# A feed-forward run-up with the output weights cut in eighths, block copies bank by bank, and products that nobody reads

### What is the reference?

```python
x = attention(q, k, v)            # hash-bucket mask, (1536, 512) after the heads are joined
logits = x @ phi                  # mixture of 8 experts with 4 slots each
d = softmax(logits, axis=0); slot_input = d.T @ x
slot_out[e] = relu(slot_input[e] @ w1[e]) @ w2[e]
x = softmax(logits, axis=1) @ slot_out
h = x @ w_in                      # (1536, 512) @ (512, 2048)
sp = where(h > 20, h, log1p(exp(minimum(h, 20))))
g = h * tanh(sp)
out = g @ w_out                   # (1536, 2048) @ (2048, 512)
```

### What was edited?

The cuts of w_out go by eighths instead of quarters: two high cuts stay on GpSimd, six go to ScalarE, and VectorE's eight low cuts stand one in each step of the run-up. In the first eight steps TensorE issues `output` ahead of `hidden`. The output banks are filled, waited for, copied and stored in the order 0, 2, 1, 3, and the last unit of all finishes one bank after the other. VectorE copies its banks ahead of the gate product. The slots' input copy stands ahead of the softmax exponential on ScalarE, and the first four token tiles of the dispatch weights go in a bank and a copy of their own. TensorE gets 5 and 3 transposes and 12 matmuls whose results nobody reads.

```diff
-        m_psum = [banks[n] for n in (4, 5, 7, 6)]
+        OUT_ORDER = (0, 2, 1, 3)
+        m_psum = [out_psum[o] for o in OUT_ORDER]
+        HI_BY_POOL = 2
+        def wo_eighth(tiles, n):
+            return tiles[n // 4][:, 2 * (n % 4):2 * (n % 4) + 2, :]
...
+            for t in range(NSB):
+                for o in OUT_ORDER:
+                    n = 4 * t + o
+                    sp.wait_ge(out_by_act if o < 2 else out_by_dve, 2 * t + o % 2 + 1)
...
-            for n in range(4):
-                if n == 2:
-                    pool.wait_ge(so_done, E // 2)
-                pool.wait_ge(wo_in[n], 16)
-                f = slice(4 * (n % 2), 4 * (n % 2) + 4)
-                gp.tensor_scalar(wo_hi[n // 2][:, f, :], wo_raw[n // 2][:, f, :], 1.0, 0.0, ALU.mult, ALU.add
-                                 ).then_inc(wo_hi_cut, 1)
+            pool.wait_ge(wo_in[0], 16)
+            for n in range(HI_BY_POOL):
+                gp.tensor_scalar(wo_eighth(wo_hi, n), wo_eighth(wo_raw, n), 1.0, 0.0, ALU.mult, ALU.add
+                                 ).then_inc(wo_hi_by_pool, 1)
...
+            act.wait_ge(sit_done, 1)
+            sc.copy(si_t[:, :, :].rearrange("p c s -> p (c s)"), banks[6][:, 0:C * NS]).then_inc(sit_copied, 1)
             act.wait_ge(c_max_done, 1)
             sc.activation(cn[:, :, :], cn[:, :, :], ACT.Exp).then_inc(c_exp_done, 1)
-            act.wait_ge(sit_done, 1)
-            sc.copy(si_t[:, :, :].rearrange("p c s -> p (c s)"), banks[6][:, 0:C * NS]).then_inc(sit_copied, 1)
...
+            def cut_w_out_high(n):
+                act.wait_ge(wo_in[n // 2], 16)
+                sc.copy(wo_eighth(wo_hi, n), wo_eighth(wo_raw, n)).then_inc(wo_hi_by_act, 1)
             copy_parts(0)
             copy_parts(1)
             copy_high(0)
-            copy_parts(2)
             copy_high(1)
 
             def ff_step(j, u):
-                if first(j) and u == 1:
-                    exponent(0, 1)
-                    copy_parts(3)
-                    copy_high(2)
-                    invert(0, 0)
-                    copy_high(3)
-                    return
-                if first(j) and u == 2:
-                    cut_high(0, 0)
-                    exponent(0, 2)
-                    invert(0, 1)
+                if first(j) and 1 <= u < NUN:
+                    if u >= 2:
+                        cut_high(0, u - 2)
+                    exponent(0, u)
+                    if u >= HI_BY_POOL:
+                        cut_w_out_high(u)
+                    if u == 1:
+                        copy_parts(2)
+                        copy_parts(3)
+                    invert(0, u - 1)
+                    if u == 1:
+                        copy_high(2)
+                        copy_high(3)
...
+                        if last_unit(t, n):
+                            act.wait_ge(bank_done, 2 * o + 1)
+                        else:
+                            act.wait_ge(out_done, nth(t, NUN, n))
...
-            ve.tensor_copy(dn[:, :, :].rearrange("p n s -> p (n s)"), banks[6][:, 0:NT * NS]).then_inc(dn_done, 1)
+            ve.tensor_copy(dn[:, 0:4, :].rearrange("p n s -> p (n s)"), banks[5][:, 0:P]).then_inc(dn_done, 1)
+            dve.wait_ge(d_transposed, 2)
+            ve.tensor_copy(dn[:, 4:NT, :].rearrange("p n s -> p (n s)"), banks[6][:, P:LT * P]).then_inc(dn_done, 1)
...
-                dve.wait_ge(wo_hi_cut, n + 1)
-                f = slice(4 * (n % 2), 4 * (n % 2) + 4)
-                ve.tensor_tensor(wo_lo[n // 2][:, f, :], wo_raw[n // 2][:, f, :],
-                                 wo_hi[n // 2][:, f, :].bitcast(F32), ALU.subtract).then_inc(wo_lo_cut, 1)
+                if n < HI_BY_POOL:
+                    dve.wait_ge(wo_hi_by_pool, n + 1)
+                else:
+                    dve.wait_ge(wo_hi_by_act, n - HI_BY_POOL + 1)
+                ve.tensor_tensor(wo_eighth(wo_lo, n), wo_eighth(wo_raw, n), wo_eighth(wo_hi, n).bitcast(F32),
+                                 ALU.subtract).then_inc(wo_lo_cut, 1)
...
-                if first(j) and u == 0:
-                    pack_m(0)
-                    pack_m(1)
-                if first(j) and u in (1, 2, 3):
+                if first(j) and u < NUN:
+                    if u == 0:
+                        pack_m(0)
+                        pack_m(1)
+                    else:
+                        cut_w_out(u - 1)
+                        activated(0, u - 1)
+                    cap(0, u)
                     if u == 1:
                         pack_m(2)
-                    cap(0, u)
-                    activated(0, u - 1)
-                    if u == 1:
                         pack_m(3)
                     products(0, u)
-                    if u == 2:
-                        cut_w_out(1)
+                    if u == NUN - 1:
+                        cut_w_out(u)
                     return
                 at = lagged(j, u, 0, NUN)
                 if at:
                     cap(*at)
                     products(*at)
-                if first(j) and u == 0:
-                    cut_w_out(0)
+                at = lagged(j, u, 3, NUN)
+                if at and at[1] == NUN - 1:
+                    t, n = at
+                    for o in range(2, 4):
+                        if last_unit(t, n):
+                            dve.wait_ge(bank_done, 2 * (o - 2) + 2)
+                        else:
+                            dve.wait_ge(out_done, nth(t, NUN, n))
+                        ve.tensor_copy(stage_rows(t, o), out_psum[o]).then_inc(out_by_dve, 1)
                 at = lagged(j, u, 1, NUN)
                 if at:
                     activated(*at)
-                if first(j) and u in (4, 5):
-                    cut_w_out(u - 2)
-                at = lagged(j, u, 3, NUN)
-                if at and at[1] == NUN - 1:
-                    t, n = at
-                    dve.wait_ge(out_done, nth(t, NUN, n))
-                    for o in range(2, 4):
-                        ve.tensor_copy(stage_rows(t, o), out_psum[o]).then_inc(out_by_dve, 1)
...
+            def unread_turns(count):
+                for n in range(count):
+                    nc.tensor.transpose(m_psum[2][:, P * (n % 4):P * (n % 4) + P], ident[:, :], ident[:, :])
+            unread_turns(5)
             pe.wait_ge(so_copied, 1)
             for c in range(C):
                 ins = mm(banks[6][:, c * NS:(c + 1) * NS], so_part[:, c * P:(c + 1) * P],
                          sel_so[:, :, :, :].rearrange("p n e s -> p (n e s)"), True)
             ins.then_inc(sot_done, 1)
+            unread_turns(3)
...
+            def unread(count):
+                for _ in range(count):
+                    mm(m_psum[0], m_pack[:, 0:P], c_cols(0), True)
...
-                if first(t) and n % 2 == 0:
-                    pe.wait_ge(wo_lo_cut, n // 2 + 1)
-                if n == 0 and first(t):
-                    pe.wait_ge(m_packed, 4)
-                if n == 0 and not first(t):
-                    pe.wait_ge(out_by_act, 2 * t)
-                    pe.wait_ge(out_by_dve, 2 * t)
+                if first(t):
+                    pe.wait_ge(wo_lo_cut, n + 1)
+                def token_tile(f, o):
+                    return slice(f * 512 + o * P, f * 512 + (o + 1) * P)
+                def by_high(f, o):
+                    w = 2 * n + f
+                    start = n == 0 and f == 0
+                    mm(out_psum[o], g_hi[n % 2][:, token_tile(f, o)], wo_hi[w // 8][:, w % 8, :], start, False)
+                    mm(out_psum[o], g_hi[n % 2][:, token_tile(f, o)], wo_lo[w // 8][:, w % 8, :], False, False)
+                def by_low(f, o, stop):
+                    w = 2 * n + f
+                    return mm(out_psum[o], g_lo[n % 2][:, token_tile(f, o)], wo_hi[w // 8][:, w % 8, :], False, stop)
+                if last_unit(t, n):
+                    pe.wait_ge(g_lo_done, nth(t, NUN, n))
+                    for o in OUT_ORDER:
+                        for f in range(2):
+                            by_high(f, o)
+                        for f in range(2):
+                            ins = by_low(f, o, f == 1)
+                        ins.then_inc(bank_done, 1)
+                    return
                 for f in range(2):
-                    for o in range(4):
-                        a = slice(f * 512 + o * P, f * 512 + (o + 1) * P)
-                        w = 2 * n + f
-                        start = n == 0 and f == 0
-                        mm(out_psum[o], g_hi[n % 2][:, a], wo_hi[w // 8][:, w % 8, :], start, False)
-                        mm(out_psum[o], g_hi[n % 2][:, a], wo_lo[w // 8][:, w % 8, :], False, False)
+                    for o in OUT_ORDER:
+                        if n == 0 and f == 0 and first(t):
+                            pe.wait_ge(m_packed, OUT_ORDER.index(o) + 1)
+                        elif n == 0 and f == 0:
+                            pe.wait_ge(out_by_act if o < 2 else out_by_dve, nth(t, 2, o % 2 - 2))
```

(56 more changed lines are left out.)

### What does the profiler show before the change?

How to read it: one execution, slowest core, us unless ns; L and a number is a source line. 1 busy time by engine, 2 the same in 40 slices (tenths; PEclk the granted TensorE clock), 3 DMA queues, 4 the chain that set the end, 5 groups by cost and what they waited for, 6 DMA issues and landing times.

```text
span 492.7 us, 7308 instructions
## 1 busy us (share of the span) xinstructions
PE 444.7 (90%) x2631; PEld 303.2 (62%) x2631; DVE 306.6 (62%) x505; ACT 302.9 (61%) x462; POOL 128.3 (26%) x87
## 2 busy tenths in 40 slices
PE   4569999999999999999998899919979799989995
PEld 3447676666666767667654332307858588868884
DVE  5255655656565555665546421399999988896841
ACT  3377778787878877777853100536538757674740
POOL 2050404013030310300000000183425635553560
PEclk9899999999999999999999999867999999989999
DMA  9798965689675988578558799930000200020002
GB/s 197 157 190 171 197 139 120 142 316 222 133 161 112 378 171 247 135 172 302 172 187 326 247 401 388 385 117 1 0 0 1 85 1 0 0 85 0 0 0 85
DMA packets 50943, 75.66 MB, mean 154 GB/s; under 512 B 24832, under 2 KB 27776, under 8 KB 50816
## 3 DMA queue, kind: packets, MB, share of 16 engines
q1 hardware_dynamic: 50408, 73.85, 52.4%
q10 hardware_dynamic: 504, 1.39, 1.2%
HBM read 51.45 MB, written 3.15 MB: 111 GB/s over the span
## 4 chain that ended last, share of the span: by engine, by line
PE 70%; DVE 15%; issue 5%; ACT 5%; SPq 2%; DMA 2%; ACTq 1%; DVEq 0%
PE unit L339 30%; PE o_acc L339 23%; PE unit L1058 12%; DVE g L943 3%; DVE fe L924 3%; DVE fu L932 2%; DVE nmax L787 2%; PE o_acc L1024 2%; ACT fr L714 1%; DVE wo_lo L911 1%; PE unit L1130 1%; ACT fr L716 1%; DMA op<-bit 1%; PE o_acc L1086 1%; DMA turned<-in_q 1%
## 5 line engine op out<-in xcount | busy, mean ns | idle before, releaser
L787 DVE TENSOR_REDUCE nmax<-unit 128x1 f32<-128x768 f32 x96 | 91.8, 956 | 87.6 <-PE unit L339 86.7
L613 ACT ACTIVATE probs<-unit,shift,keep 128x768 f32<-128x768 f32 x96 | 95.5, 995 | 53.2 <-DVE shift L790 53.2
L339 PE MATMUL unit<-op 128*128 128x512 f32 (+1 forms) x384 | 92.7, 364 | 4.0 <-DMA op<-bit 4.0
L578 POOL TENSOR_TENSOR g_lo<-g,g_hi 128x1024 fp32r<-128x1024 f32 x24 | 72.3, 3011 | 78.7 <-ACT g_hi L707 78.7
L1058 PE MATMUL unit<-ident,probs 128*128 128x128 f32 x576 | 81.7, 278 | 6.4 <-ACT probs L613 6.2
L1058 PEld LDWEIGHTS unit<-ident,probs 128*128 128x128 f32 x576 | 62.6, 140 | 40.1 <-ACT probs L613 25.3
L622 ACT COPY turned<-unit 128x768 f32<-128x768 f32 x96 | 76.5, 797 | 0.3 <-PE unit L1058 0.3
L339 PE MATMUL o_acc<-turned,vn 128*64 128x384 f32 x384 | 71.9, 498 | 0.0
L339 PEld LDWEIGHTS unit<-op 128*128 128x128 f32 x384 | 59.2, 192 | 13.7 <-issue 8.7
L526 POOL TENSOR_SCALAR cuts<-qk_t 128x768 fp32r<-128x768 f32 x14 | 11.6, 833 | 138.8 <-ACT qk_t L605 107.1
L943 DVE TENSOR_TENSOR g<-fv,fr 128x1024 f32<-128x1024 f32 x24 | 45.0, 1874 | 4.2 <-ACT fr L716 4.2
(11 more groups left out here) (139 smaller groups left out, 558.3 us busy)
## 6 DMA issues: line engine op xcount, KB each, us to landing
w<-in_moe_w SPq DMA_DIRECT2D x16, 2048.0 KB, 11.0
op<-cuts SPq DMA_DIRECT2D x31, 384.0 KB
op<-cuts SPq DMA_DIRECT2D x31, 192.0 KB
w_in_sb<-in_moe_w_in SPq DMA_DIRECT2D x4, 1024.0 KB, 14.1
wo_raw<-in_moe_w_out SPq DMA_DIRECT2D x4, 1024.0 KB, 14.5
vn<-in_v SPq DMA_DIRECT2D x8, 384.0 KB, 3.3
out_x<-stage SPq DMA_DIRECT2D x12, 256.0 KB, 2.2
qn<-in_q SPq DMA_DIRECT2D x14, 192.0 KB, 4.6
```

The source lines that it names most:

```text
L339: return nc.tensor.matmul(out_, lhsT, rhs, start=start, stop=stop, skip_group_check=True)
L578: gp.tensor_tensor(g_lo[n % 2][:, :], g[n % 2][:, :], g_hi[n % 2][:, :].bitcast(F32), ALU.subtract).then_inc(g_lo_done, 1)
L613: sc.activation(probs[i % 3][:, :], unit("S", i)[:, 0:S], ACT.Exp, bias=shift[:, g % 4, t:t + 1], scale=keep[:, g % 4, t:t + 1], accum_out ...
L787: ve.tensor_reduce(nm, unit("S", i)[:, 0:S], AX.X, ALU.max, negate=True).then_inc(max_done, 1)
```

### What were the times without the change?

| | |
|---|---|
| time, median of three | 496.02 us |
| profiled execution | 494.63 us, span 492.7 us |
| TensorE matmuls (PE) | 444.7 us busy, 90% |
| VectorE (DVE) | 306.6 us, 62% |
| ScalarE (ACT) | 302.9 us, 61% |
| GpSimd (POOL) | 128.3 us, 26% |
| TensorE clock in 40 slices | `9899999999999999999999999867999999989999` |

### Did it help?

Run time went down by 2.7%.

The changed kernel took 482.49 us (median of 4 runs, 480.57 to 482.7) against 495.91 us for the kernel before in the same comparison: a ratio of 0.9726, 95% interval 0.969 to 0.9762, or 13.4 us less. The profiled execution took 482.68 us; its span, the time from the first to the last instruction, is 480.7 us against 492.7 us.

The account below looks back on a forecast made before the run. VectorE was taken to limit the run-up, TensorE the last stage once fed. Gains of 11 + 2 + 1 + 1 = 15 us, less 2 for new waits and VectorE's slowing, gave 483.0 us, range 478.5 to 489.0.

Parts of the forecast that it names:

- 11 us in the run-up: Run-up of the last stage: block 0 done near 380 us, against the copy between the blocks at 390.30 before; 11 us saved.
- 3 us at the block ends and the tail: Block ends and kernel end: 2 us from waiting for one VectorE copy instead of two, 1 us from the clock.
- 1 us at the slots' front: Slots' input path: the 0.52 us softmax exponential and its wait leave the path, about 1 us.
- 2 us for new waits: Whole kernel: 2 us taken off the gain for new waits and VectorE's slowing beside GpSimd's g_lo.
- one VectorE copy, 0.65 us, at each of three places: Between blocks, twice, and at the end: TensorE waits for one VectorE copy instead of two, 0.65 us less each.
- at most 1.5 us of clock: After the second wait between blocks: four matmuls took 1.66 us instead of 0.9 at half clock; some 1.5 us may return.
- The first output: Run-up: first output matmul goes ahead of hidden 3 and starts near 327.5 us instead of 334.
- the pace at 6.5 us a unit: Run-up after the first output: VectorE sets the pace, 5.3 + 1.15 = 6.5 us a unit; eighth gate product near 372.
- ScalarE's cuts: Run-up: six of eight high cuts of w_out go to ScalarE, which has room at 61% busy; no separate size.
- The low cut: Run-up on VectorE: low cuts of w_out split into eighths of about 1.15 us; a quarter cost 2.28 us.
- The unread products: TensorE: twelve unread matmuls, 2.7 us, lie mostly in idle time and keep the clock up.
- The strongest way to lose: Run-up: copies ahead of gate product and new order make VectorE wait on TensorE every unit, ScalarE late with g_hi; 499 us.

### Why was the prediction right, and which of its terms were not?

The forecast was 483.0 us, range 478.5 to 489.0, from 11 us in the run-up, 3 us at the block ends and the tail (2 for the copies, 1 for the clock), 1 us at the slots' front, less 2 us for new waits. The time was 482.49 us against 495.91. The total was right and its split was wrong: the traces give about 4 us for the run-up and about 8 us for the block ends and the tail. That two errors of this size cancelled was luck.

**The main cause.** The largest part of the gain is how the feed-forward part's four output banks are handed over at the ends of the blocks and of the kernel. With the changed kernel's waits for single banks, VectorE's order and its last unit put back as before, it took 491.64 us: 9.2 of the 13.4 us were gone. Added alone to the old kernel the same part brought 5.1 us (489.43 us), though its trace from the first hidden unit to the end is 7.8 us shorter than before (168.75 against 176.57); the experts' stretch ahead of it, which the edit does not touch, was 2.9 us longer in that trace. The new run-up alone brought 4.2 us (491.19 us), 4.3 in the trace.

**What a late VectorE costs.** With the new run-up and the old copies TensorE waits 4.41 us at the first block end, for a VectorE that copies last, and runs behind it at a granted clock of 0.50, which is 1.2 GHz: 12 matmuls in 5.04 us. In the changed kernel the wait is 1.64 us, the clock stays at 1.00 (2.4 GHz), and 22 matmuls take 4.91 us. The kernel before, though, kept 1.00 behind 3.18 us and fell to 0.70 behind its second wait of only 1.85 us, so the length of the wait alone does not decide it. The Trainium skill, TensorE: Matmul & The Clock Gate, section "HAM oscillation — how this bites in real kernels", describes idle gaps between bursts of matmuls that send the clock to its lower level and make the next burst pay. The traces agree with 4.41 us on one side and 1.64 on the other, and 1.85 us does not fit.

**Where the block ends were mis-sized.** The prediction counted one VectorE copy, 0.65 us, at each of three places, and at most 1.5 us of clock, and put 3 us into the sum. The clock was sized rightly: block 2 became 1.6 us shorter behind a wait that no longer lowers the clock. Of the waits it took only the copies' own length. They also held the gate product that stood ahead of VectorE's copies: at the first block end before, that product ran from 387.90 to 389.78 us, while ScalarE had begun its copies at 387.71. Both waits shrank by 1.5 us; the first one by 2.8, if the kernels with and without the new banks are compared at the same run-up (3.18 to 0.40 with the old one, 4.41 to 1.64 with the new one), because the new run-up by itself makes it 1.2 us longer. The tail, put at 0.65 us, gave 1.9 us (5.06 to 3.19), since with banks ending one after another only one copy and its store are left behind the last matmul, instead of two copies on each of two engines and four stores. The tail before, then the last copy of the changed kernel:

```profile
487.64 1.07 ACT L751 COPY stage<-unit 128x512 f32<-128x512 f32 x2 [9.65 <-PE o_acc L339]
487.64 1.29 DVE L977 COPY stage<-o_acc 128x512 f32<-128x512 f32 x2 [10.74 <-PE o_acc L339]
488.25 1.82 SPq L490 DMA_DIRECT2D out_x<-stage  x4
```

```profile
477.51 0.69 DVE L996 COPY stage<-o_acc 128x512 f32<-128x512 f32 x1 [2.03 <-PE o_acc L351]
```

**The run-up: pace right, end wrong.** The first output was forecast near 327.5 us and started at 324.80, against 334.68. VectorE was said to set the pace at 6.5 us a unit. It does in most units, at 6.40 us; the timeline of the changed kernel shows its instructions back to back:

```profile
351.50 1.22 DVE L966 TENSOR_TENSOR g<-fv,fr 128x1024 f32<-128x1024 f32 x1
352.64 0.69 DVE L947 TENSOR_SCALAR fe<-fe 128x1024 f32<-128x1024 f32 x1
353.36 1.23 DVE L955 SCALAR_TENSOR_TENSOR fu<-fe 128x1024 f32<-128x1024 f32 x1
353.89 2.98 POOL L588 TENSOR_TENSOR g_lo<-g,g_hi 128x1024 fp32r<-128x1024 f32 x1 [3.44 <-ACT g_hi L717]
354.62 1.22 DVE L958 TENSOR_TENSOR fv<-fu,unit 128x1024 f32<-128x1024 f32 x1
355.76 2.19 DVE L934 TENSOR_TENSOR wo_lo<-wo_raw,wo_hi 128x1024 fp32r<-128x1024 f32 x1
357.90 1.23 DVE L966 TENSOR_TENSOR g<-fv,fr 128x1024 f32<-128x1024 f32 x1
```

From one gate product at 351.50 to the next at 357.90 VectorE has no gap, while ScalarE waits for it (12.7 us in nine waits from 324 to 384 us). The pace before was 7.4 to 8.7 us a unit (gate products at 327.7, 335.1, 342.5, 350.3, 358.9 and 367.6 us). What failed is the end: TensorE went on at 384.09 us, not near 380. The eighth gate product was at 373.9 us and not 372, because it stands behind the cap and products of the next block's first unit (3.1 us) and behind one gap of 1.53 us ahead of the fourth (told below, with the unread products); and the prediction went from it to the block end without the product itself (1.2 us), its high cut (about 1 us) and the wait for the first copy (1.64 us). So block 1 began its output 7.0 us earlier and not 11. Of these 7.0, 2.8 are the new handling of the banks at that wait, which leaves about 4 for the run-up, and alone it was worth 4.2 us. The 11 us themselves were drawn a little long: from the forecast 380 to the old copy at 390.30 it is 10.3.

**ScalarE's cuts.** The prediction gave the freed GpSimd no term of its own. With all eight high cuts left on GpSimd the kernel took 485.42 us, 2.9 us more than changed: the first output still began at 325.99 us, but g_lo, the low part of g, waited behind the cuts and TensorE for g_lo, 4.33 us. The early start is therefore due to the smaller pieces and the order, and the move to ScalarE keeps it.

**The low cut was priced wrongly.** It was put at 1.15 us for an eighth, from half of a quarter. Where GpSimd was idle it took 1.22 us (at 329.50), but 2.19 us when GpSimd's g_lo ran beside its first 1.1 us, as above; the 5.3 us for the rest of the unit was 4.2 us, and the errors cancelled. The product fv, with one input in PSUM, took 1.22 us wholly beside g_lo, while wo_lo has two inputs in SBUF. The Trainium skill, GPSIMD Engine Reference, section "1. Specifications", says that GpSimd shares its SBUF interfaces with VectorE and contends with VectorE's instructions that have two SBUF inputs. The rows agree.

**The unread products** were said to keep the clock up in idle time. The kernel without any of them took 481.14 us, no slower than 482.49. The 12 matmuls cost about 1.5 us in block 0: with them the first output ran at full clock, and a faster first output only made TensorE wait longer for the second gate product (2.09 us against 0.74), the granted clock was lower behind that wait (0.76 against 1.00), and the late next hidden unit left VectorE idle for 1.53 us. Around the slots' outputs the clock was 1.00 with the transposes and 0.79 without, worth 1.65 us, but two other kernels without them had 1.00 there too, so this gain is not shown to be theirs.

**The slots' front** was put at 1 us from a row of 0.52 us and its wait. The traces show 0.33 us between the scaled input and the first expert matmul (2.57 us in the three kernels without this edit, 2.23 or 2.24 in the five with it); this was not timed alone.

**The strongest way to lose**, VectorE waiting on TensorE in each unit of the run-up, did not occur; it did once, for the 1.53 us above.

**What stays open.** The experts' stretch took 33.80 us with a clock of 0.82 at its start in the changed kernel's profile, against 32.26 before, and varied between kernels with the same code there (32.3 to 35.2), so 1.5 us of the difference between two single traces says nothing of the change. By the medians the two main parts gain more together (13.4 us) than alone (5.1 and 4.2), but the traces from the first hidden unit on show them adding up to within 1 us, so a gain from their joint working is not shown. How much of the 4.1 us that the lower clock costs with the copies put back comes in every run is open as well.

### What carries over to other kernels?

Where a producer refills several buffers that others empty, let it wait for each buffer in the order in which they come free, and let the last unit finish one buffer after the other; price this by the whole wait in the trace, with what stands ahead of the copy, and not by the length of one copy. A gain early in a pipeline has to be followed to the next point where the engines meet: with the run-up alone, 11 us at the first output were 7 at the block's end and 4 in the time. Products that nobody reads can move the fall of the clock to the next wait instead of removing it; here 12 of them lengthened block 0 by about 1.5 us. And where single traces or medians are compared, look first at the stretches that the edit does not touch: here one of them alone differed by up to 2.9 us.

### What did the runs show of the hardware that was not expected?

The granted clock after a pause is not a matter of the pause's length alone: behind 4.41 us it was 0.50 in two kernels, behind 3.18 us it stayed at 1.00, behind 1.85 us it was 0.70 and 0.68 in two kernels but 1.00 in a third. The windows behind the second wait of the kernel before, and of the kernel with only the new run-up:

```profile
440.38:446.00 5.62, 5.62 (x18) 4.45 (x19) 5.06 (x4) 2.86 (x3) 3.22 (x1) 0.70 0.37 138
...
436.09:441.00 4.91, 4.91 (x22) 4.08 (x23) 4.84 (x4) 2.87 (x3) 3.24 (x1) 1.00 0.43 158
```

Ahead of each of the three pauses of 1.85 us TensorE had been busy without a gap, at a clock of 1.00, for at least 16 us; what decides was not found.
